# Gated linear attention and two mixtures of experts: attention rebuilt token-major, in half-batch units of two heads, with the first expert mixed in from the sixth unit

**Profile.** The page is one execution under the profiler, slowest core; times in us unless marked ns, Lnnn a source line. Parts: engine busy times, 40 slices in busy tenths (PEclk is TensorE's granted clock), DMA queues, the critical chain, the costliest instruction groups (busy, mean ns, idle before and its releaser), DMA issues.

```text
span 1102.8 us, 17710 instructions
## 1 busy us (share of the span) xinstructions
PE 1059.2 (96%) x6717; PEld 989.5 (90%) x6717; DVE 396.3 (36%) x760; ACT 336.2 (30%) x673; POOL 70.4 (6%) x85
## 2 busy tenths in 40 slices
PE   5879999999999999999999999999999999999895
PEld 4658999999998999999999999999999999999642
DVE  6775565555553322222222222222222222222323
ACT  6873444334342232111112311111131222222322
POOL 1060000000000032000001300000050000000000
PEclk9998999999999999999999999999999999999998
DMA  9743322232210303000000300000012004020594
GB/s 236 182 99 57 64 50 38 44 67 57 47 23 17 120 1 116 1 0 0 0 1 1 114 0 0 0 0 0 0 40 76 1 1 172 0 76 1 182 368 175
DMA packets 106146, 66.84 MB, mean 61 GB/s; under 512 B 80113, under 2 KB 100337, under 8 KB 106097
## 3 DMA queue, kind: packets, MB, share of 16 engines
q1 hardware_dynamic: 106096, 66.17, 21.6%
HBM read 56.72 MB, written 4.72 MB: 56 GB/s over the span
## 4 chain that ended last, share of the span: by engine, by line
PE 92%; DVE 5%; ACT 1%; issue 1%; DMA 0%; DVEq 0%; ACTq 0%
PE ph L1314 12%; PE po L1333 12%; PE ph L1316 12%; PE po L1335 12%; PE po L1334 12%; PE ph L1315 12%; PE bT L1257 3%; PE bSY L1291 3%; PE bST L1297 3%; PE bSY L1287 2%; PE bSY L1273 1%; PE bSY L1274 1%; PE po L1500 1%; PE ph L1485 1%; DVE G L987 1%
## 5 line engine op out<-in xcount | busy, mean ns | idle before, releaser
L1034 DVE SCALAR_TENSOR_TENSOR h_lo<-ph,h_hi 128x384 fp32r<-128x384 f32 x256 | 142.6, 557 | 533.4 <-ACT h_hi L757 533.0
L757 ACT ACTIVATE h_hi<-ph 128x384 fp32r<-128x384 f32 x256 | 126.0, 492 | 507.6 <-PE ph L1316 507.4
L1314 PE MATMUL ph<-xT,w_hi 128*128 (+1 forms) x768 | 268.8, 350 | 3.4 <-DVE xT L1027 3.4
L1333 PE MATMUL po<-w_hi,h_hi 128*128 128x384 f32 x768 | 261.3, 340 | 0.4 <-DVE h_lo L1034 0.4
L1316 PE MATMUL ph<-xT,w_lo 128*128 (+1 forms) x768 | 258.6, 337 | 0.0
L1315 PE MATMUL ph<-xT,w_hi 128*128 (+1 forms) x768 | 258.2, 336 | 0.0
L1335 PE MATMUL po<-w_hi,h_lo 128*128 128x384 f32 x768 | 257.4, 335 | 0.0
L1334 PE MATMUL po<-w_lo,h_hi 128*128 128x384 f32 x768 | 257.4, 335 | 0.0
L1314 PEld LDWEIGHTS ph<-xT,w_hi 128*128 128x128 f32 x768 | 145.2, 189 | 9.5 <-issue 9.5
L1333 PEld LDWEIGHTS po<-w_hi,h_hi 128*128 128x128 f32 x768 | 144.5, 188 | 1.4 <-DVE h_lo L1034 0.7
L1315 PEld LDWEIGHTS ph<-xT,w_hi 128*128 128x128 f32 x768 | 145.3, 189 | 0.0
(11 more groups left out here) (170 smaller groups left out, 883.9 us busy)
## 6 DMA issues: line engine op xcount, KB each, us to landing
v<-in_moe_w_dram SPq DMA_DIRECT2D x15, 1536.0 KB, 10.7
raw<-in_moe_w_dram SPq DMA_DIRECT2D x8, 1536.0 KB, 7.8
k_in<-in_k_dram SPq DMA_DIRECT2D x32, 144.0 KB, 3.3
q_in<-in_q_dram SPq DMA_DIRECT2D x32, 144.0 KB, 3.7
v_in<-in_v_dram SPq DMA_DIRECT2D x32, 144.0 KB, 3.1
out_dram<-out_sb SPq DMA_DIRECT2D x5, 768.0 KB, 5.9
x<-in_f_logit_dram SPq DMA_DIRECT2D x3, 1152.0 KB, 7.6
x<-yT SPq DMA_DIRECT2D x16, 144.0 KB, 2.8
```

The source lines that it names most:

```text
L757: a.activation(h_hi[:, f % 2, :], ph[f % 2][:, 0:BLK], ACT.Relu).then_inc(h_hi_done, 1)
L1034: d.scalar_tensor_tensor(out=h_lo[:, f % 2, :], in0=ph[f % 2][:, 0:BLK], scalar=0.0, in1=h_hi[:, f % 2, :].bitcast(F32), op0=ALU.max, op1= ...
L1314: t.matmul(bank, wh, xh, start=(kk == 0), stop=False, skip_group_check=True)
L1333: t.matmul(bank, hh, w2_hi[:, f, :], start=(f == 0), stop=False, skip_group_check=True)
```

**Old kernel.**

| | us |
|---|---|
| median of 3 runs (1107.33 to 1108.79) | 1107.58 |
| span of the profiled execution, first to last instruction | 1102.8 |
| PE busy | 1059.2 (96%) |
| DVE busy | 396.3 (36%) |
| ACT busy | 336.2 (30%) |
| POOL busy | 70.4 (6%) |

**Reference program.**

```python
f = 1.0 / (1.0 + np.exp(-f_logit))
for t in range(S):
    state = f[:, :, t, :, None] * state + np.einsum('bhd,bhe->bhde', k[:, :, t], v[:, :, t])
    y[:, :, t] = np.einsum('bhd,bhde->bhe', q[:, :, t], state)
...
for e in range(E):
    h = np.maximum(x @ w1[e], 0.0)
    out += p[:, e:e + 1] * (h @ w2[e])
...
slot_input = d.T @ x        # d: softmax of x @ phi over the tokens
...
return (c @ slot_out)       # c: softmax of x @ phi over the slots
```

**Change tried.** Attention is rewritten; the two mixtures keep their code but for the order in which expert 0 starts.

- A unit is now two heads and half a batch (384 tokens, 3 chunks): 32 units. Two units share a **quad** (four heads of the half, `m = u // 2`) whose gates, keys, queries and values are loaded as [128 tokens, 4 heads x 48], three DMAs each, 12 for a quad.
- Gates: Exp, clamp, Ln on 128x576 in place, then the running sums of the logs come from PE: `causal` as the stationary operand on each chunk, and a product with ones for what came before it (steps C and D, five fp32 products of 192 columns for a quad of an even half, six for an odd one). POOL adds up the chunks' logs. ACT takes exp of the sums and of their negative (`grow`), DVE multiplies by k and q (`scale_kq`). The scan, the inversion's refinement and half of the transposes are gone.
- T turns scaled queries and keys of a unit (six transposes), S takes six score products, each on the 64 rows of one head, and six (even half) or four (odd half) products of 48 columns for the states, Y takes six products with the masked scores and four or six with the states, each for 48 columns of the array. One DVE instruction masks all scores of a unit (128x768).
- `first_stage` writes one list of steps for all engines: an opening with the first five units, and from the sixth unit on four pieces of expert 0 in each unit (nine products each). X splits the rows of a half as soon as its four units are done, on rows that SP carried to `x_raw`. The flag is read eight times, once for each half, by SP, ACT and DVE.

```diff
-UNIT_MIXED = "S0 P T0 Y0 P S1 T1 P P Y1 T2 S2 P P T3 Y2 N K P S3 P T4 P P P Y3 T5 S4 P P Y4 T6 S5 P T7 P Y5 P P"
-UNIT_ALONE = "S0 T0 T1 S1 Y0 S2 T2 Y1 S3 T3 Y2 S4 K N Y3 S5 T4 T5 Y4 T6 T7 Y5"
+OPENING = (
+    "G0 L0 C0 D0 G1 L1 T0 T1 C1 D1 S0 S1 Y0 Y1 T2 T3 G2 L2 S2 S3 C2 D2 Y2 Y3 "
+    "W0 W1 T4 G3 S4 L3 X0 W2 Y4 C3"
+)
+HALVES, UNITS, PER_HALF = 8, 32, 4
+LAG = 5
...
+    for u in range(LAG, UNITS + 1):
+        n = 4 * (u - LAG)
...
+        steps.append(("T", u, None))
+        steps.append(pieces[n])
...
+        steps.append(("S", u, None))
...
+        steps.append(pieces[n + 1])
+        if u % PER_HALF == 0:
+            steps.append(("X", u // PER_HALF - 1, None))
...
+        steps.append(pieces[n + 2])
+        steps.append(("Y", u, None))
+        if m + 1 < UNITS // 2:
+            steps.append(("D" if u % 2 else "C", m + 1, None))
+        steps.append(pieces[n + 3])
...
+            def next_loads(u):
+
+                m = u // 2 + 3
+                if m < QUADS and m > 2:
+                    sp.wait_ge(c_filled, 2 * (m - 1))
+                    sp.wait_ge(log_summed, 2 * (m - 1))
+                    load_f(m)
+                m -= 1
+                if m < QUADS:
+                    sp.wait_ge(kd_done, 2 * m)
+                    sp.wait_ge(qd_done, 2 * m)
+                    load_kq(m)
+                    load_v(m)
...
+            for u in range(UNITS):
+                rows_out(u)
+                if u % 2:
+                    next_loads(u)
+                if u % PER_HALF == PER_HALF - 1:
+                    redo(u // PER_HALF)
...
+                a.activation(of(kd), logs, ACT.Exp).then_inc(grown, 1)
+                a.activation(of(qd), logs, ACT.Exp, scale=-1.0).then_inc(c_taken, 1)
...
+            def x_high(k):
+                b, late = divmod(k, 2)
+                stepped(k)
+                for par in range(2):
+                    act.wait_ge(rows_in[par], ROWS * (k + 1))
+                act.wait_ge(y_final, k + 1)
...
+                    mm = t.matmul(into, causal[:], lg[:, c], start=True, stop=before_it is None, skip_group_check=True)
+                    if before_it is not None:
+                        mm = t.matmul(into, ones_f[:], before_it, start=False, stop=True, skip_group_check=True)
...
+                    for hh in range(2):
+                        rows = slice(WIN * hh, WIN * (hh + 1))
+                        mm = t.matmul(banks[:, hh, cols], kT[s][rows, cols], qT[s][rows, cols], start=True, stop=True)
...
+                        mm = t.matmul(bank[WIN * hh:WIN * hh + D, cols], v_in[m % 2][:, c, head * D:(head + 1) * D],
+                                      masked[s][:, hh, c, :], start=True, stop=not inter, skip_group_check=True)
```

More of the change, by code:

```diff
@@ L342, in row_pieces @@
             for hh in range(2):
[L343 to L351 removed]
+                head = (2 * r + hh) * D
@@ L352, in build @@
+                at_row = head
+                while at_row < head + D:
+                    n = min(head + D, (at_row // P + 1) * P) - at_row
+                    pieces.append((WIN * hh + at_row - head, at_row // P, at_row % P, n))
+                    at_row += n
+            return pieces
+        ROW_LOADS = [16 * len(row_pieces(r)) for r in range(PER_HALF)]
+        assert PER_HALF == 4 and ROW_LOADS[0] + ROW_LOADS[2] == ROW_LOADS[1] + ROW_LOADS[3]
         ROWS = ROW_LOADS[0] + ROW_LOADS[2]
-        q_dram = q.rearrange("b h (p j) d -> (b h) p j d", j=TP)
@@ L610, in _, with load_f @@
-            loads(0, NP - 1, False)
-            redo(0)
-            with sp.Fori(1, B - 1) as b:
-                batch(b, False)
-                redo(b)
-            batch(B - 1, True)
-            redo(B - 1)
-            sp.wait_ge(xl_done, NC * B)
+            def load_f(m):
+                b, late, h0 = place(m)
+                for c in range(BT):
+                    sp.dma_start(f_in[m % 2][:, c].rearrange("p (h d) -> p h d", d=D),
+                                 f_dram[b, BT * late + c, :, h0:h0 + QH]).then_inc(f_landed[m % 2], 16)
@@ L1103, in _ @@
-            batch(B - 1, True, True)
+            dve.wait_ge(zeroed, N_ZEROED)
+            for kind, i, f in STEPS:
+                if kind == "G":
+                    clamp(i)
+                elif kind in ("C", "D"):
+                    scale_kq(i, int(kind == "D"))
+                elif kind == "T":
+                    turn(i)
+                elif kind == "S":
+                    scores(i)
+                elif kind == "X":
+                    x_low(i)
+                    if i == 0:
+                        shares()
+                elif kind == "h":
+                    h_low(0, i // 2, i % 2, f)
+                elif kind == "s" and f == FT - 1:
+                    if i == 0:
+                        dve.wait_ge(pn_done, 1)
+                    take_sums(0, i // 2, i % 2)
@@ new lines, in scores @@
+            def scores(u):
+                m, i = divmod(u, 2)
+                s = set_of(u)
+                banks = pair_of(u)
+                pe.wait_ge(kT_done, u + 1)
+                pe.wait_ge(qT_done, u + 1)
+                for c in range(BT):
+                    cols = slice(c * P, (c + 1) * P)
+                    for hh in range(2):
+                        rows = slice(WIN * hh, WIN * (hh + 1))
+                        mm = t.matmul(banks[:, hh, cols], kT[s][rows, cols], qT[s][rows, cols], start=True, stop=True)
+                mm.then_inc(s_filled, 1)
+                bank = last_of(u)
+                at_least(pe, y_taken, before(u) + 1)
+                pe.wait_ge(v_landed[m % 2], loaded(m))
+                for c in range(BT - 1 if carried(u) else BT):
+                    for hh in range(2):
+                        head = 2 * i + hh
+                        mm = t.matmul(bank[WIN * hh:WIN * (hh + 1), c * D:(c + 1) * D], kd[m % 2][:, c, head, :],
+                                      v_in[m % 2][:, c, head * D:(head + 1) * D], start=True, stop=True)
+                mm.then_inc(p_filled, 1)
```

1097 lines of the change are left out of this document (473 added, 624 removed).

**Forecast.** PE, busy for 96% of 1102.8 us, was taken to bound the kernel. 1102.8 - 28.4 - 5.6 + 4 + 5 = 1077.8 us of span, plus 4.8 to the median, gave 1082.6, so 1083 us; range 1062 to 1106.

**After the run.** Run time went down by 3.0%.

The changed kernel takes 1074.23 us (median, 1072.19 to 1075.61), the kernel before 1108.01 in the same session: a ratio of 0.9698, 95% interval 0.9673 to 0.9723, so 3.0% less. Forecast were 1083 us in a range of 1062 to 1106. The profiled execution took 1075.53 us with a span of 1073.8. Two executions of the kernel before in a later session (4961 and 5144 us, at a granted clock of 1.00; the other nine took 1104.8 to 1111.5) are left out of all ratios as a slow state, and what made them slow is not known.

A forecast was written before the change was run, and what follows sets the result against it.

The forecast's parts named there:

- likeliest case: Whole kernel: first expert product at 56 us, PE full behind it, 1083 us in all; chance 0.56.
- opening: Stretch before the first expert product: it starts at 56 us against 84.36, 28.4 us less.
- attention on PE, 27 units against 12 old ones: Mixed stretch: 27 new units at 4.68 us take 126.4 us of PE against 132.0, 5.6 us less.
- 1.2 GHz behind the first product: Start of the mixed stretch: half clock costs the same 2.6 us as before, so no change.
- wait (a), T for D: Mixed stretch: transposes of an even unit wait for sums D, 0.3 us in 13 units, 4 us more.
- wait (b), X: Mixed stretch: ACT stands at X for `y_final`, making T's keys late; 0.7 us in seven halves, 5 us more.
- from the span to the median: Whole kernel: the median of the runs lies 4.8 us over the profiled span (1107.58 against 1102.8).
- Rival 2: Scores and outputs: row halves don't run together, pairs cost more; 6.2 us a unit, 1124 us, slower; chance 0.11.
- the opening's end held by SP, x_high waiting for `y_final`, not for rows: Opening: SP's ordered issues give `y_final` at 52.0 us, and the first row split and expert product wait for it.
- The 24 loads behind phi: Opening: SP's loads for later quads, issued behind phi at 0.67 us each, delay `y_final`.
- The 26.8 us for the end of phi's issue: Opening: SP is through with issuing phi, blocked 6.5 us behind a weight load, at 26.8 us.
- I take the same 2.6 us: Start of the mixed stretch: clock at 1.2 GHz there too, as PE waits some 8 us; cost 2.6 us.

The follow-up runs named there:

- e7: Changed kernel with a unit's six score products issued head by head instead of in alternating pairs of row halves; 1084.3 us.
- e1: Changed kernel with the next quad's sums (C or D) issued before the unit's outputs Y instead of behind them; 1070.4 us.
- e11: Changed kernel with sums before outputs, flag and `y_final` before the loads behind a half's last unit, and last X before the last expert piece; 1066.6 us.
- e9: e8 with GpSimd instead of SyncE issuing the first expert's weight loads, dp and phi, and a weight copy placed before the first X; 1058.2 us.
- e10: As e9, but ScalarE issues the two weight loads, dp and phi; 1061.6 us.
- after_again: The changed kernel run once more, unaltered; 1074.6 us.
- e2: Changed kernel with quad 2's k and q loads issued right behind its gate logits, and dp and phi later; 1075.4 us.
- e5: e4 with quad 3's k and q before the rows of units 2 and 3, dp behind quad 2's q, and phi last; 1071.3 us.
- e6: Changed kernel with the first expert mixed in from unit 8 instead of unit 5, so the opening takes eight units; 1093.6 us.
- e3: Changed kernel with each half's flag read and `y_final` given before the loads that follow the half's last unit; 1073.1 us.
- e4: Changed kernel with both the early quad 2 loads of e2 and the early flag of e3; 1073.0 us.
- e8: Changed kernel with e5's SyncE order, e1's sums before outputs, and the last X before the last expert piece; 1061.6 us.

**Why the prediction came true, point by point.**

Its direction, range and likeliest case (the opening near 56 us, PE full behind it) are right; its time, 1082.6 before rounding, is 8.4 us too long. By its own terms, in us, changed kernel's profiled execution against that of before:

| term | forecast | measured |
|---|---|---|
| opening | -28.4 | -29.7 (84.36 to 54.70) |
| attention on PE, 27 units against 12 old ones | -5.6 | -8.6 |
| 1.2 GHz behind the first product | 0 | -2.6 (none now, before by the forecast's figure) |
| wait (a), T for D | +4 | +6.1 |
| wait (b), X | +5 | +2.2 |
| not accounted for, between | 0 | +0.3 |
| behind the experts | 0 | +3.2 |
| from the span to the median | +4.8 | +0.4 |

- *Attention on PE.* Between the first product and the last outputs (350.56 us) attention's own records take 107.9 us from start to start, and 963 of the expert's take 195.4 ns in place of 173, 21.6 us for changes of mode and stalls. Less the 6.1 of wait (a) that is 123.4 us, against 126.4 forecast and 132.0 worked out for the old units. The forecast counted 27 full units, but one T and two of C or D are not among them (T5 stands ahead of the first product, units 30 and 31 have no next quad). A full unit costs 4.62 us, where 4.68 was forecast: T 0.67, the scores 0.98 with the way in (0.9 forecast), the states 0.53 (0.69), Y 1.45, C or D 0.99. Rival 2 falls: pairs run together, and e7 puts a price on it, 0.33 us a unit for the order alone.
- *The opening.* The size was right, the reason only half. The step "the opening's end held by SP, x_high waiting for `y_final`, not for rows" did not hold the first product: the chain came through quad 2's q and unit 4. By its own path, 1.3 us shorter, the product could have started at about 53.4 (an estimate from ScalarE's idle time). The step was mis-sized too: `y_final` came at about 49.6 and not at 52.0. The 24 loads behind phi took 0.55 us each but for two stretched ones, 0.59 on average, and not 0.67; and 0.9 us are a slip in the sum, since 34 issues of 0.67 behind 26.8 end at 49.6 and not at 50.5. So that 56 lies near 54.7 is in part luck: a path that was sized too long stood in for one that was overlooked. What was missed is that quad 2's k and q, behind phi's block and eight more issues, have a chain of their own behind them: scaling, T4, S4, masks, Y4 and C3, at half clock from 39.8 us on. The 26.8 us for the end of phi's issue were right (26.88), but not their parts: the three issues of the gates took 6.91 us where 2 were forecast, and phi's 3.03 where 6.5 were.
- *The clock.* "I take the same 2.6 us" was wrong: the granted clock was back at 1.00 at 53.5 us, as PE had been busy since 47.8, so the mixed stretch began at 2.4 GHz.
- *Wait (a)* was the right place, with 0.51 us in 12 units in place of 0.3 in 13. e1 shows that D is its cause.
- *Wait (b).* ScalarE waited for `y_final` as described, 13.7 us in seven halves with the opening's, but PE didn't wait in the mixed stretch until the last X (2.2 us at 361.1), and there VectorE's `take_sums` was the reason, not SyncE. The forecast had ScalarE stand at X for 3.1 us in each half (8.4 to 11.5) and T's keys come 0.7 us too late; ScalarE stood there for 1.5 us on average in the mixed stretch (9.3 us in six halves), and the slack was just enough. The wait is real, though: move the sums forward by one step (e1) and five waits of 0.3 to 0.8 us appear, which the flag's place takes away (e11).
- *From span to median.* 4.8 us was read as what lies around the span. What lies around it is 1.7 to 1.9 us (1075.53 against 1073.8). The rest goes with the clock of the profiled execution, and so does most of the 3.2 behind the experts: 16 us of the tail are at 1.2 GHz in before and 24 in the changed kernel. Runs of before span 1102.6 us at a mean clock of 0.988 and 1108.8 at 0.982; the profile shown was one of the shortest.

So the errors of size are 1.3 in the opening, 6.0 in the mixed stretch, -3.2 behind it and 4.4 around the span: 8.4 before rounding.

What stays open: what sets the number and length of the stretches at 1.2 GHz in the tail (16 us in before and in e9, 30 in e10, in all).

**What to carry to other kernels.**

Units that run alone cost their chain of engines (10.8 us here), mixed in they cost their work (4.6 us): getting three of them under other work was worth more than making all of them leaner. Where two paths end close together, an edit of one shows little or nothing, and neither does one of the other; try both before either is given up, and look one unit further for what the gain runs into. Before a single profiled time is taken as the base of a sum, compare its granted clock with that of other runs.

**What the runs showed of the hardware.**

- Products on two row halves that alternate in the program start 7 ns apart, six pairs in 0.87 us to the first product of the states. In blocks of one half and then the other, twelve records start at nine times over 1.20 us: PE overlaps across the border of the blocks, by more than the one record that stands there; which of the records are whose half the trace doesn't say. The Trainium skill, TensorEngine Tiling (Array Packing), Key Properties, says that tiles work independently of each other; the alternating order agrees fully, the blocks only in part.
- A change from the full array into row halves costs about 0.2 us (an estimate from these starts): 0.27 lies between the last full-array product and the first score product, where full-array products follow each other in 0.173, and the first pair of score records takes 0.21 to the next one, the later ones 0.11. The way back costs as much: behind the states or the outputs the last record takes 0.15 to 0.20 (0.05 and 0.10 from record pair to record pair inside) and the first expert product 0.28 to 0.29. Behind T, which uses the full array, the expert product takes 0.26, but the last record of T only 0.03: together no more than without a change.
- In five of the profiled executions a stretch of 3.4 us at 1.2 GHz follows right behind PE's wait of 2.2 us at the last X (after_again, e2, e5, e6, e7), in others none (the changed kernel, e1, e3, e4). e8 to e11, without that wait, have none there. Such a stretch costs 1.7 us, half its length (an estimate).
- A DMA issue on SyncE takes 0.55 us, and a single one up to 6.1 us (e9) while 3 MB of weights move, whichever engine issued the weights; one on ScalarE took 9.49 (e10).
